# Clustered attention and two token/channel mixers on one core: weight splits, one-hot rows and transposes in a new order

### What does this kernel compute?

```python
def _attn_ref(q, k, v, centroids):                # q, k, v: 2 x 8 x 768 x 64; centroids: 8 x 16 x 64
    q_assign = argmax(einsum('bhsd,hcd->bhsc', q_n, c_n), -1)    # q_n, k_n, c_n: rows scaled to length 1
    k_assign = argmax(einsum('bhsd,hcd->bhsc', k_n, c_n), -1)
    mask = q_assign[:, :, :, None] == k_assign[:, :, None, :]
    scores = where(mask, D ** -0.5 * q @ k.T, -1e9)
    return softmax(scores) @ v                     # 2 x 8 x 768 x 64

def _moe_ref(x, w_tok1, w_tok2, w_ch1, w_ch2):     # x: 2 x 768 x 512
    h = maximum(x.transpose(0, 2, 1) @ w_tok1, 0) @ w_tok2       # 768 -> 256 -> 768 over tokens
    u = x + h.transpose(0, 2, 1)
    return u + maximum(u @ w_ch1, 0) @ w_ch2       # 512 -> 1536 -> 512 over channels

def _moe2_ref(x, w_theta, w_tok_r, w_tok_i, w_ch):
    theta = x @ w_theta
    y = w_tok_r @ (x * cos(theta)) + w_tok_i @ (x * sin(theta))
    u = x + y
    return u + maximum(u @ w_ch, 0)
```

### Which lines change?

1. POOL's part of pair 0: `W_TOK1` is split straight after `split_qk(1)`, ahead of the first `x_out`; `W_TOK2` takes its place after `split_v(1, 0)`, and nothing is split after `scale_q`.
2. SP's part of each pair: `oh_in(p + 1, 0)` is issued ahead of `load_qk(p + 2)`.
3. The opening: PE has 4 idle transposes ahead of its first matmul, and then 5, 12 and 8 instead of 6, 6 and 6, and 10 new ones behind the first two scores. DVE normalises the centroids of the second batch after the first two row maxima instead of ahead of `argmax_first`.
4. End of attention: the first token step `token_in(0, 0)` moves ahead of the last two `weighted_v`, with its split (`x_hi`, `x_lo`) in step 11 of pair 7; the last `o_transpose` comes after token step 3 instead of 2.
5. Token MLP: the 8 transpose groups of a batch go round six PSUM banks (2 to 7) instead of two (2 and 3), with the waits that this needs.

```diff
+        XT_BANK = (2, 3, 4, 5, 6, 7)
@@ sync: pair @@
                 load_v(p + 1)
+                oh_in(p + 1, 0)
                 if not last:
                     sp.wait_ge(s_sims, p + 3)
                     load_qk(p + 2)
-                oh_in(p + 1, 0)
@@ gpsimd: pair @@
                     split_qk(p + 1, second=first)
+                if first:
+                    split_weights(W_TOK1[0])
...
-            pair(0, first=True, weights=(*W_TOK1, *W_TOK2))
+            pair(0, first=True, weights=W_TOK2)
@@ tensor: opening @@
+            pe.wait_ge(s_const, 7)
+            idle_work(4)
             pe.wait_ge(s_same_head, 4)
...
-                idle_work(6)
+                idle_work(12 if side else 5)
                 pe.wait_ge(s_onehot, side + 1)
                 oh_transpose(bank=6 - side)
-            idle_work(6)
+            idle_work(8)
             next_score(0, 0, first_of_all=True)
             next_score(0, 1, first_of_all=True)
+            idle_work(10, bank=7)
@@ tensor: end of attention and token MLP @@
+            def x_transposes(b):
                 for i in range(2 * DT):
                     half, d = i // DT, i % DT
                     n = 2 * DT * b + i
-                    if n >= 2:
-                        pe.wait_ge(s_xt, n - 1)
+                    if i >= len(XT_BANK):
+                        pe.wait_ge(s_xt, n - len(XT_BANK) + 1)
+                    elif b:
+                        pe.wait_ge(s_u, 2 * DT * b)
+                        pe.wait_ge(s_xt, 2 * DT * b)
+                    elif i == 2:
+                        pe.wait_ge(s_pt_lo, 2 * NG)
+                    elif i == 4:
+                        pe.wait_ge(s_x_bank, 4 * NP)
+                    elif i == 5:
+                        pe.wait_ge(s_oh_rows, NP)
                     for t in range(HT):
-                        mm = pe.transpose(ps[:, 2 + i % 2, t * P:(t + 1) * P],
+                        mm = pe.transpose(ps[:, XT_BANK[i % len(XT_BANK)], t * P:(t + 1) * P],
...
+            def token_out(b):
...
-                    if n < 2:
-                        pe.wait_ge(s_pt_lo, 2 * NG)
-                    elif n == 2:
-                        pe.wait_ge(s_x_bank, 4 * NP - 1)
-                    elif n == 3:
-                        pe.wait_ge(s_oh_rows, NP)
+                    if i < 4:
+                        pe.wait_ge(s_xt, 2 * DT * b + i + 3)
...
+            token_in(0, 0)
+            pe.wait_ge(s_pt_lo, 12 * 2 * NP)
+            pe.wait_ge(s_x_bank, 4 * NP - 1)
+            weighted_v(1, 1, 0)
+            weighted_v(1, 1, 1)
+            for t in range(1, NT):
+                token_in(0, t)
+                if t == 3:
+                    pe.wait_ge(s_ot, 4 * NP)
+                    o_transpose()
+            x_transposes(0)
+            token_out(0)
+            for t in range(NT):
+                token_in(1, t)
+            x_transposes(1)
+            token_out(1)
@@ scalar: pair @@
+                    if last and s == 11:
+                        act.wait_ge(s_score, NG)
+                        act.wait_ge(s_x, 4 * 4)
+                        x_hi(0, 0)
@@ vector: opening, pair @@
-            normalised(1, 0)
-            normalised(1, 1)
...
+                    if last and s == 11:
+                        x_lo(0, 0)
...
             row_max(0, 0, 0)
             row_max(1, 1, 1)
+            normalised(1, 0)
+            normalised(1, 1)
             pair(0, first=True)
```

More of the change, by code:

```diff
@@ L581, in pair, with idle_work @@
                         o_transpose()
-            def idle_work(n):
+            def idle_work(n, bank=1):
                 for i in range(n):
-                    pe.transpose(ps[:, 1, (i % 4) * P:(i % 4 + 1) * P], ident[:], ident[:])
+                    pe.transpose(ps[:, bank, (i % 4) * P:(i % 4 + 1) * P], ident[:], ident[:])
+            pe.wait_ge(s_const, 7)
+            idle_work(4)
             pe.wait_ge(s_same_head, 4)
@@ L608, in _, with token_in @@
             pair(NP - 1, last=True)
-            pe.wait_ge(s_pt_lo, 12 * 2 * NP)
-            pe.wait_ge(s_x_bank, 4 * NP - 1)
[L611 to L632, removed]
+            def token_in(b, t):
+                pe.wait_ge(s_xs, NT * b + t + 1)
+                if t == 0:
+                    arrived(pe, W_TOK1)
+                    pe.wait_ge(s_exp, NG)
+                    if b:
+                        pe.wait_ge(s_h, JT * b)
+                xs = [x_s[:, i, :].rearrange("p (h t c) -> p h t c", h=4, t=NT)[:, :, t, :] for i in range(2)]
+                for j in range(JT):
+                    ws = [tok1_s[:, i, t, j * P:(j + 1) * P] for i in range(2)]
+                    mm = product(ps[:, j, :].rearrange("p (h c) -> p h c", h=4), ws[0], ws[1], xs[0], xs[1],
+                                 t == 0, t == NT - 1)
+                    if t == NT - 1:
+                        mm.then_inc(s_h_pe, 1)
+            def x_transposes(b):
                 for i in range(2 * DT):
@@ L816, in o_out, with x_hi @@
                 copy(o_t[:], ps[:, 6, 0:HS]).then_inc(s_ot, 1)
+            def x_hi(b, t):
+                view = "p (h t c) -> p h t c"
+                copy(x_s[:, 0, :].rearrange(view, h=4, t=NT)[:, :, t, :],
+                     x_tok[:, 4 * b * NT:4 * (b + 1) * NT, :].rearrange("p (h t) c -> p h t c", h=4)[:, :, t, :]
+                     ).then_inc(s_xs_hi, 1)
             def pair(p, first=False, last=False):
@@ L861, in _ @@
                     act.wait_ge(s_h_pe, JT * b)
[L862 to L865, removed]
+                    act.wait_ge(s_x, 4 * 4 * (b + 1))
+                for t in range(0 if b else 1, NT):
                     if b == 0 and t == 3:
                         o_out(4 * NP - 1)
[L868 to L871, removed]
+                    x_hi(b, t)
                 if b:
@@ L880, in _ @@
                     act.wait_ge(s_xt_pe, 2 * DT * b + i + 1)
-                    copy(x_t[:, i // DT, i % DT, :], ps[:, 2 + i % 2, 0:HS]).then_inc(s_xt, 1)
+                    copy(x_t[:, i // DT, i % DT, :], ps[:, XT_BANK[i % len(XT_BANK)], 0:HS]).then_inc(s_xt, 1)
             def u_hi(c, slot):
@@ L1085, in denominators, with x_lo @@
                 dve.reciprocal(rden[:, j, :], rden[:, j, :]).then_inc(s_rden, 1)
+            def x_lo(b, t):
+                dve.wait_ge(s_xs_hi, NT * b + t + 1)
+                view = "p (h t c) -> p h t c"
+                hi, lo = (x_s[:, i, :].rearrange(view, h=4, t=NT)[:, :, t, :] for i in range(2))
+                xv = x_tok[:, 4 * b * NT:4 * (b + 1) * NT, :].rearrange("p (h t) c -> p h t c", h=4)[:, :, t, :]
+                dve.tensor_tensor(lo, xv, hi, ALU.subtract).then_inc(s_xs, 1)
             def pair(p, first=False, last=False):
@@ L1124, in _ @@
             denominators(2 * NP - 1, 1)
[L1127 to L1132, removed]
             def u_lo(c, slot):
@@ L1138, in u_lo @@
                                   parts[:, bass.ds(slot * 2 * CH, CH)], ALU.subtract).then_inc(s_us, 1)
-            for t in range(NT):
+            for t in range(1, NT):
                 x_lo(0, t)
```

### Where does the old version spend its time?

The page is one execution under the profiler, slowest core; times in us unless marked ns, Lnnn a source line. Parts: engine busy times, 40 slices in busy tenths (PEclk is TensorE's granted clock), DMA queues, the critical chain, the costliest instruction groups (busy, mean ns, idle before and its releaser), DMA issues.

```text
span 678.3 us, 11306 instructions
## 1 busy us (share of the span) xinstructions
PE 661.5 (98%) x4050; PEld 635.9 (94%) x4050; DVE 382.3 (56%) x650; ACT 321.7 (47%) x619; POOL 191.7 (28%) x140
## 2 busy tenths in 40 slices
PE   7899899999999998999999999999999999999998
PEld 6889799999999997889999999999999999999997
DVE  6889798989899895443212212312378336661142
ACT  4787778787787884344202102202478125520010
POOL 5568254554525854106200000200243000060000
PEclk8999999999999999999999999999999999999999
DMA  6584745537473611102100000100421000000022
GB/s 217 104 196 127 182 101 119 144 76 173 79 185 79 145 47 47 47 0 94 63 1 0 1 1 0 46 0 1 140 86 55 16 1 1 1 1 1 0 94 94
DMA packets 16976, 46.92 MB, mean 69 GB/s; under 512 B 3024, under 2 KB 5072, under 8 KB 16944
## 3 DMA queue, kind: packets, MB, share of 16 engines
q1 hardware_dynamic: 16944, 46.48, 25.9%
HBM read 24.15 MB, written 3.15 MB: 40 GB/s over the span
## 4 chain that ended last, share of the span: by engine, by line
PE 95%; DVE 2%; ACT 1%; DMA 1%; issue 1%; SPq 0%
PE ps L459 20%; PE ps L457 20%; PE ps L458 20%; PE ps L497 9%; PE ps L505 5%; PE ps L489 5%; PE ps L506 5%; PE ps L490 5%; PE ps L471 3%; PE ps L512 2%; DMA kb<-oh_rows 1%; PE ps L707 1%; PE ps L480 1%; PE ps L640 1%; ACT x_t L780 0%
## 5 line engine op out<-in xcount | busy, mean ns | idle before, releaser
L780 ACT ACTIVATE pt_hi<-ps 128x384 fp32r<-128x384 f32 x192 | 85.0, 489 | 42.9 <-PE ps L497 42.0
L1100 DVE TENSOR_TENSOR pt_lo<-ps,pt_hi 128x384 fp32r<-128x384 f32 x192 | 97.3, 548 | 9.6 <-ACT pt_hi L780 8.3
L1073 DVE TENSOR_REDUCE neg_max<-ps 128x1 f32<-128x768 f32 x96 | 91.1, 950 | 20.0 <-PE ps L490 19.4
L811 ACT ACTIVATE prob<-ps,neg_max 128x768 f32<-128x768 f32 x96 | 86.8, 904 | 6.3 <-DVE neg_max L1073 6.3
L894 ACT ACTIVATE g_s<-ps 128x384 fp32r<-128x384 f32 x48 | 23.6, 492 | 138.9 <-PE ps L459 138.9
L459 PE MATMUL ps<-u_s,ch_s 128*128 128x384 f32 (+1 forms) x256 | 85.5, 334 | 0.0
L457 PE MATMUL ps<-u_s,ch_s 128*128 128x384 f32 (+1 forms) x256 | 85.5, 334 | 0.0
L458 PE MATMUL ps<-u_s,ch_s 128*128 128x384 f32 (+1 forms) x256 | 85.5, 334 | 0.0
L497 PE MATMUL ps<-ident,prob 128*128 128x128 f32 x576 | 82.4, 277 | 0.5 <-DVE pt_lo L1100 0.4
L497 PEld LDWEIGHTS ps<-ident,prob 128*128 128x128 f32 x576 | 66.5, 142 | 10.0 <-issue 2.3
L489 PE MATMUL ps<-ka,qa 128*128 128x384 f32 x192 | 70.9, 369 | 5.1 <-DMA kb<-oh_rows 3.0
(11 more groups left out here) (147 smaller groups left out, 1374.0 us busy)
## 6 DMA issues: line engine op xcount, KB each, us to landing
stage<-ch_dram SPq DMA_DIRECT2D x9, 768.0 KB, 4.4
qa<-pair_s SPq DMA_DIRECT2D x30, 192.0 KB, 3.0
ka<-pair_s SPq DMA_DIRECT2D x30, 192.0 KB, 4.0
raw<-q_dram SPq DMA_DIRECT2D x8, 384.0 KB, 4.4
raw<-k_dram SPq DMA_DIRECT2D x8, 384.0 KB, 4.6
raw_v<-v_dram SPq DMA_DIRECT2D x8, 384.0 KB, 4.3
out_dram<-act_u SPq DMA_DIRECT2D x16, 192.0 KB, 1.9
qb<-pair_s SPq DMA_DIRECT2D x15, 192.0 KB, 3.4
```

The source lines that it names most:

```text
L780: return act.activation(o, i, ACT.Copy)
L811: act.activation(prob[:, slot, :].rearrange("p (c k) -> p c k", c=2), ps[:, 2 * slot:2 * slot + 2, 0:HS], ACT.Exp, bias=neg_max[:, s:s + 1 ...
L1073: dve.tensor_reduce(neg_max[:, s:s + 1], ps[:, 2 * slot2:2 * slot2 + 2, 0:HS], AX.XY, ALU.max, negate=True).then_inc(s_max, 1)
L1100: dve.tensor_tensor(pt_lo[at], ps[:, 4 + u, 0:HS].rearrange("p (k q) -> p k q", k=HT), pt_hi[at], ALU.subtract).then_inc(s_pt_lo, 1)
```

### How long did it take before?

| | |
|---|---|
| profiled execution, its span | 680.13 us, 678.3 us |
| PE busy | 661.5 us, 98% of the span |
| PEld, DVE, ACT, POOL busy | 94%, 56%, 47%, 28% |
| DMA | 46.92 MB, of which 24.15 MB read from HBM |
| attention | about 3 to 262 us |
| token MLP, both batches | about 262 to 303 us |
| channel MLP and second mixer | to the end |

### What was expected?

PE was taken to bound the kernel, busy 661.5 of 678.3 us. Terms 3.0 + 0.4 + 1.4 + 1.4 + 3.0 = 9.2 us off 680.13 gave 670.9, predicted as 671.0 us, range 668.2 to 674.8.

### Faster or slower?

The kernel now needs 1.5% less time.

The changed kernel takes 670.41 us (median of 4 runs, 670.06 to 672.05) against 679.98; the ratio is 0.9854, with a 95% interval of 0.9827 to 0.988. The prediction was 671.0. The profiled execution took 670.66 us, its span is 668.9, so 9.4 us went out of the span.

| start of (us) | before | after | won by then |
|---|---|---|---|
| first exponential | 18.58 | 17.64 | 0.9 |
| score at step 10 of pair 0 | 43.69 | 41.88 | 1.8 |
| score at step 10 of pair 1 | 76.85 | 71.91 | 4.9 |
| last products with the values | 259.37 | 254.49 | 4.9 |
| first transposes of the token MLP | 270.12 | 263.89 | 6.2 |

A forecast was written before the change was run, and what follows sets the result against it.

The forecast's parts named there:

- One-hot rows of the second pair: Pair 1: PE's 3.0 us wait for the one-hot copy into `kb` goes whole; range 2.4 to 3.0 us.
- removes both causes: Pair 1's late one-hot copy: loads queued ahead of it, sent late as SP waits for `split_qk(2)`; both removed, 3.0 us.
- Pair 0: PE's 0.7 us stop at 43 us for the same kind of copy: 0.4 us won, between 0 and 0.7.
- Opening: Chain to the first exponential: DVE's reordering and PE's idle transposes win 1.4 us; ends 0.2 and 2.2 us.
- End of attention: PE's 1.4 us wait for `o_sum` filled by one token step of 1.39 us: 1.4 us won, range 0.7 to 1.4.
- Transposes: Token MLP: six banks spare PE waits for ACT's copies, 1.5 us per batch, 3.0 in both; bounds 1.6 and 3.2.
- The first rival: Opening gives little or nothing: clock stays at half, 12 transposes hold the chain; 672.1 or 672.8 us; chance 0.18.
- The sign that was to decide it: Opening: the prediction is wrong if the first exponential comes at 18.4 us or later; 16.4 to 17.6 forecast.
- The second: Rival: pair 1's rows still land late as PE arrives some 2 us earlier; 672.6 or 674.3 us; chance 0.14.
- The third: Rival: loads behind the one-hot copy crowd it, PE waits 3.2 us in each of five pairs; 687 us; chance 0.05.

### Why was the prediction right, and where not?

The sum was 9.2 us in the profile; 9.4 were measured. Every step won something where it was said to. That the sum is this close is in part luck: the opening fell 0.5 short, and pair 0 and the transposes gave 0.3 more each. By its steps:

- One-hot rows of the second pair, 3.0: 3.1 between the points of the table. The size was right. The claim that the change "removes both causes" was read too much into: each edit alone was enough (3.3 us by the means, 4.0 by the medians; 3.5 and 3.0 expected), and the second adds only room. That room may be what the opening needs: the opening alone was 3.6 to 4.3 slower in the kernel before, with SP's order it was 1.2 to 1.8 slower than SP's order alone, and with both orders it pays. Both orders and the opening without the rest were not run.
- Pair 0, 0.4 of 0.7: all 0.7 went, the upper bound. With one load instead of three ahead the copy was in time.
- Opening, 1.4: 0.9 in the profile. The idle transposes held the second one-hot as worked out, at the half clock, until 13.65 (14.0 predicted), and the scores ran at the full clock. Two things were missing. ACT's table load was in no term; it ends at 17.62 and takes 0.2 us of the gain. And the term's working stopped at the first exponential: whether an earlier PE meets work that does not come earlier. Up to about 17.6 us it does not; beyond that it does. First exponentials at 17.64, 17.05 and 16.25 us ended in spans of 668.9, 669.0 and 668.6, since the earlier two lost 1.1 and 1.2 us more again: 0.4 at 21 us for `pt_lo`, behind the moved centroid operations, and 0.7 and 0.8 at 37 us for the one-hot, behind POOL's token-weight split.
- End of attention, 1.4: 1.35 in the table, 1.2 by experiment. ACT and DVE fitted in their idle time as predicted.
- Transposes, 3.0: 1.64 and 1.64, 3.3 by experiment. The bound of 1.6 taken from the view of waits was too low by half.

The prediction's reading of the earlier trace rows was short: the view lists eight rows. Two that it left out, 3.1 us at the program's start and 1.4 us for the first exponential, fell to 2.0 and 0.5, and all five that it took are in places that the change touches, not four. PE's idle time fell from 16.8 to 6.7 us, further than the 9 us forecast.

The first rival was half right (half clock, 12 transposes late), but the clock rose in time for the scores. The sign that was to decide it, a first exponential at 18.4 us or later, cannot be judged by one profile: the same opening gave 17.64 us here and 19.37 in the run with the late token step. The second fell: PE waited for no one-hot row, though with 0.1 us or less in hand in pair 1 (issued at 69.33, landed 2.5 later, score at 71.91); that it just sufficed was not worked out. The third fell: 2.1 us to landing with the load right behind in pairs 2 to 5, 2.5 in pair 1. What made it 2.5 there was not isolated; with SP's order alone it was 2.1 in pair 1 with the load just as near. Here the trace agrees with the Trainium skill (DMA: Bandwidth & Descriptors, "Queues, rings and completion order") that a ring is worked off in order: the copy was late with three loads ahead of it and not with the loads behind. Landing is another matter. In pair 1 of the kernel before, the keys were issued at 69.75 and the first one-hot copy at 70.53; by these rows the copy landed at 75.0 and the keys at 76.3:

```profile
raw<-k_dram SPq DMA_DIRECT2D x1, 384.0 KB, 6.5
...
qb<-oh_rows SPq DMA_DIRECT2D x1, 48.0 KB, 4.5
```

The rule of the Trainium skill on PE-mode transposes (TensorE: Matmul & The Clock Gate, Part 4), that the full clock does not engage for them, does not hold here: without them the kernel was 2.6 us slower, and full speed came at 25.2 instead of about 14 us.

### What carries over to other kernels?

Making the bound engine earlier pays only if the transfers and splits that it meets later are not tied to something else; the same opening was worth 1.4 to 2.2 us in one kernel and cost about 4 in the other. So undo each part in the finished kernel, and do not only add it alone to the old one. Follow the same points through both timelines even where two medians agree: a gain and a loss can cancel. Where a copy is small and awaited, issue it ahead of the large ones, even if these then wait with it. Read a saving on pipelined instructions from starts, not from the listed idle time.

### What did the runs show of the hardware?

- A DVE TENSOR_SCALAR on 128x6 in SBUF waited for the end of a running POOL operation: 2.33, 0.96 and 0.87 us, where it takes 0.16 when POOL is idle. Not every operation on SBUF does: the RECIPROCAL on the same 128x6 tile took its usual 0.19 us inside a POOL split (at 235.15 in the kernel before, POOL from 234.97 to 238.47). DVE operations that read PSUM took their usual 0.36 us beside POOL.
- When the full clock is granted differs between runs of one and the same opening: the first exponential came at 17.64, 17.05, 19.37, 17.64, 16.94 and 19.45 us in six profiled executions.
- The length of a stop of PE alone does not tell whether the clock falls. After one of 4.25 us the granted clock was 0.50 until 84 us, and after one of 1.94 us (DVE's part alone, 43 us) it was 0.50 as well; after 3.03 us in the kernel before, and after 1.78 us in the run with the opening alone, it stayed full.
